# First tiles, gate products, digit rounds and one spread matmul rearranged in a three-stage kernel

### Which function is being tuned?

```python
def _attn_ref(q, k, v):                      # 4 x 8 heads x 768 x 64
    for t in range(S):
        state = gamma * state + k_t (outer) v_t
        y[:, :, t] = scale * (q_t @ state)
def _moe_ref(x, w_gate, w1, w2):             # 8 experts, cap = 384
    logits = x @ w_gate
    for idx in argsort(-logits.flatten()):
        tok, e = idx // E, idx % E
        if assigned[tok] >= 0 or counts[e] >= cap:
            continue
        assigned[tok] = e; counts[e] += 1
    out[rows of e] = relu(x[rows of e] @ w1[e]) @ w2[e]
def _moe2_ref(x, w_in, w_out):               # 512 -> 2048 -> 512
    return elu(x @ w_in) @ w_out
```

### What was edited?

Six things change.

- Start: the table for q is loaded one place earlier, one more warm-up matmul comes behind the first scores, the third tile too has its next scores behind it, and the inter-tile product comes ahead of the wait for the masked scores. The shared weights' loads are spread over tiles 4 to 21 in place of 1 to 21.
- Gate: three groups of four matmuls (24, 16 and 8 columns) in place of four (16, 16, 8, 8), and one reduce in place of a copy and an add.
- Set-up copies on VectorE: from tile 6 alone to tiles 6 to 9, the large one in two halves.
- Rounds: 12 x tiles are transposed in the eight rounds, 4 behind them, with dummy matmuls in between.
- First matmuls of expert 0: ordered so that the products with the high part come first.
- Wide spread, 56 times: a matmul of 128 columns in place of 8, which takes two VectorE operations out of the search behind it and puts one ahead of it; and the transposes of the next expert's rows come in pairs ahead of a step's matmuls.

```diff
-SLOT_LINKS = 80
+SLOT_LINKS = 72
+    RAMP = 3
+    FEATURES = [n for n in range(4, TILES - 2) if n % CPB or n == 3 * CPB]
...
+            sp.dma_start(tables[:, at - n_const:n_tables], consts[:, at:at + DM]).then_inc(q_table_ld, 16)
             load_qk(1)
-            sp.dma_start(tables[:, at - n_const:n_tables], consts[:, at:at + DM]).then_inc(q_table_ld, 16)
...
                 high, middle, low = x_parts[n % 2]
-                for part, have in ((high, xt_h), (middle, xt_m)):
+                for part, have, width in ((high, xt_h, 3 * E), (middle, xt_m, 2 * E), (low, xt_l, E)):
                     pe.wait_ge(have, n + 1)
                     for j in range(KT):
-                        mm(bank[6][:, 0:2 * E], part[:, j, :], w_gate_hm[:, j, :], start=(part is high and j == 0), stop=False)
-                for j in range(KT):
-                    mm(bank[6][:, 0:E], high[:, j, :], w_gate_l[:, j, :], start=False, stop=False)
-                pe.wait_ge(xt_l, n + 1)
-                for j in range(KT):
-                    last = mm(bank[6][:, 0:E], low[:, j, :], w_gate_hm[:, j, 0:E], start=False, stop=(j == KT - 1))
+                        last = mm(bank[6][:, 0:width], part[:, j, :], w_gate_parts[:, j, 0:width], ...
...
             score(0)
-            for n in range(2):
+            warm_up(1)
+            for n in range(RAMP):
+                if n == RAMP - 1:
+                    pe.wait_ge(gate_ok, 1)
+                    gate(n - 2)
                 attend(n)
                 add_state(n)
                 score(n + 1)
-            for n in range(2, TILES):
+            for n in range(RAMP, TILES):
...
             def spread_wide(n):
                 pe.wait_ge(full_ok, n + 1)
-                mm(bank[6][:, SUMS], same_digit[:, :], tally[:, :], start=True, stop=True).then_inc(bc_done, 1)
+                mm(bank[6][:, SUMS], ones_h[:, :], tally_e[:, :, :].rearrange("p e t -> p (e t)"),
+                   start=True, stop=True).then_inc(bc_done, 1)
...
+            def up_first():
+                ...
+                for j in range(KT):
+                    pe.wait_ge(xT_hi, j + 1)
+                    mm(o, high[:, j, :], xT[0][:, j, :], start=(j == 0), stop=False)
+                    mm(o, low[:, j, :], xT[0][:, j, :], start=False, stop=False)
+                for j in range(KT):
+                    pe.wait_ge(xT_lo, j + 1)
+                    last = mm(o, high[:, j, :], xT[1][:, j, :], start=False, stop=(j == KT - 1))
...
                     if more and d >= 0:
                         transpose_slot(j + 1, j * (32 * TB) + 16 * TB, d)
+                        transpose_slot(j + 1, None, d + 1)
                     up(g + i, i, j)
                     if more and i == N1 + 1:
                         count_wide(n + 7)
-                    if more and d >= 0:
-                        transpose_slot(j + 1, None, d + 1)
...
+            moved = 8
             for n in range(DIGITS):
                 count(n)
-                spread(n)
-                transpose_x(8 + 2 * n)
-                transpose_x(9 + 2 * n)
+                keep_clock(1, P)
+                if n % 2 == 0:
+                    spread(n)
+                    transpose_x(moved)
+                    keep_clock(1, 2 * P)
+                    moved += 1
+                else:
+                    transpose_x(moved, end=1)
+                    spread(n)
+                    transpose_x(moved, first=1)
+                    transpose_x(moved + 1)
+                    moved += 2
+            transpose_x(moved)
             totals(0)
-            keep_clock(2)
+            transpose_x(moved + 1)
+            transpose_x(moved + 2)
+            keep_clock(1)
             bases(0)
+            transpose_x(moved + 3)
             keep_clock(2)
...
-                link(vec.tensor_copy(lg_second[:, :], logits[:, E:2 * E]))
-                vec.scalar_tensor_tensor(out=lg[:, n, :], in0=logits[:, 0:E], scalar=0.0,
-                                         in1=lg_second[:, :], op0=ALU.add, op1=ALU.add).then_inc(lg_ev, 1)
+                vec.tensor_reduce(lg[:, n, :], bank[6][:, 0:3 * E].rearrange("p (z e) -> p e z", e=E), AX, ALU.add).then_inc(lg_ev, 1)
...
-                    vec.tensor_reduce(tally[:, :], own[:, :, :].rearrange("p c e -> p e c"), AX, ALU.add).then_inc(full_ok, 1)
+                link(vec.tensor_reduce(tally, own[:, :, :].rearrange("p c e -> p e c"), AX, ALU.add))
+                vec.tensor_tensor(tally_e[:, :, :], tally.unsqueeze(2).broadcast_to([P, E, NT]),
+                                  const("digit_of").unsqueeze(1).broadcast_to([P, E, NT]),
+                                  ALU.mult).then_inc(full_ok, 1)
...
-                link(vec.tensor_reduce(most[:, :], bank[6][:, SUMS], AX, ALU.max))
-                link(vec.tensor_scalar(half_ok[:, :], most[:, 0:1].broadcast_to([P, 32]), float(CAP), 0.5, ALU.is_ge, ALU.mult))
-                link(vec.transpose(half_oks[:, :], half_ok[:, :]))
-                link(vec.tensor_reduce(n_digit[:, :], half_oks[:, :], AX, ALU.add))
+                link(vec.tensor_reduce(most[:, :], bank[6][:, SUMS].rearrange("p (e t) -> p t e", e=E), AX, ALU.max))
+                link(vec.tensor_scalar(n_ok[:, :], most[:, :], float(CAP), None, ALU.is_ge, ALU.add, accum_out=n_digit[:, :]))
...
                 if n == 6:
                     dve.wait_ge(c_ld, 16)
                     vec.memset(ones_b[:, :], 1.0)
-                    vec.tensor_copy(same_digit[:, :], const("same_digit"))
+                    vec.memset(ones_h[:, :], 1.0)
                     vec.memset(free[:, :], 1.0)
-                    vec.tensor_copy(iota_first, const("iota").unsqueeze(2).broadcast_to([P, P, TPG]))
+                if n in (7, 8):
+                    q = slice(P // 2 * (n - 7), P // 2 * (n - 6))
+                    vec.tensor_copy(iota_first[:, q, :], const("iota")[:, q].unsqueeze(2).broadcast_to([P, P // 2, TPG]))
+                if n == 9:
                     vec.tensor_copy(payload[:, :, 0:1].rearrange("p t o -> p (t o)"), const("token"))
                     link(vec.tensor_copy(lower_b[:, :], const("lower")))
```

More of the change, by code:

```diff
@@ L59, in shape_tables @@
         "tile_of": (s[:, None] // NT == np.arange(P // NT)[None, :]) * 1.0,
-        "same_digit": (s[:, None] % NT == s[None, :] % NT) * 1.0,
+        "digit_of": (s[:, None] % NT == np.arange(NT)[None, :]) * 1.0,
         "decay": decay[:, by_half].reshape(P, -1),
@@ L116, in build @@
     LOADS = 4
+    RAMP = 3
+    FEATURES = [n for n in range(4, TILES - 2) if n % CPB or n == 3 * CPB]
     RING = 8
     EARLY = TILES - 4
-    assert CPB - 2 == N2 // B and D == 64 and H * D == DM == 512 and N1 == 8 and N2 == 16 and TB == 3 and TILES % SET == 0
+    assert CPB - 2 == N2 // B and D == 64 and H * D == DM == 512 and N1 == 8 and N2 == 16 and TB == 3 and TILES % SET == 0 and len(FEATURES) == N2 and TILES == 8 + 3 * DIGITS // 2 + 4
     x_rows = nc.dram_tensor("x_rows", [N, DM], F32, kind="Internal").ap()
@@ L164, in build @@
         x_parts = [[sb_early(f"x_part{r}{z}", [P, KT, P], BF16) for z in "hml"] for r in range(2)]
-        w_gate_hm = sb_early("w_gate_hm", [P, KT, 2 * E], BF16)
-        w_gate_l = sb_early("w_gate_l", [P, KT, E], BF16)
+        w_gate_parts = sb_early("w_gate_parts", [P, KT, 3 * E], BF16)
         w_gate_rest = sb_early("w_gate_rest", [P, KT, E])
@@ L183, in build @@
         h_pos = [sb(f"h_pos{r}", [P, CAP]) for r in range(2)]
-        lg_second = sb("lg_second", [P, E])
+        act_warm = sb("act_warm", [P, E])
         lg = sb("lg", [P, TILES, E])
@@ L200, in build @@
         own = sb("own", [P, SET, E])
[L201 to L205, removed]
+        tally_e = sb("tally_e", [P, E, NT], F16)
+        ones_h = sb("ones_h", [P, P], F16)
+        most = sb("most", [P, NT])
         n_ok = sb("n_ok", [P, NT])
@@ L285, in build @@
         COUNTS = slice(128, 128 + SET * E)
-        SUMS = slice(320, 320 + E)
+        SUMS = slice(320, 320 + E * NT)
+        TALLY = slice(448, 448 + E)
         block = ctx.enter_context(nc.Block())
@@ L306, in feature_tile @@
         def feature_tile(n):
-            return n - n // 4 - 1 if n % 4 and n < TILES - 2 else None
+            return FEATURES.index(n) if n in FEATURES else None
         def xT_bank(n):
@@ L436, in attend @@
                 pe.wait_ge(kv_ld[n % LOADS], 16 * (n // LOADS + 1))
-                pe.wait_ge(masked, 2 * (n + 1))
                 wait(pe, xt_l, n - 1)
@@ L446, in attend @@
                            skip_group_check=True)
+                pe.wait_ge(masked, 2 * (n + 1))
                 for h in range(H):
@@ L452, in attend, with transpose_x @@
                 last.then_inc(av_done, 1)
-            def transpose_x(n):
+            def transpose_x(n, first=0, end=KT):
                 pe.wait_ge(xt_sb, n + 1 if n < TILES - 1 else TILES + 1)
                 wait(pe, x_ev, n - 3)
-                for j in range(KT):
+                for j in range(first, end):
```

(65 more changed lines are left out.)

### What does the profiler show before the change?

How to read it: one execution, slowest core, us unless ns; L and a number is a source line. 1 busy time by engine, 2 the same in 40 slices (tenths; PEclk the granted TensorE clock), 3 DMA queues, 4 the chain that set the end, 5 groups by cost and what they waited for, 6 DMA issues and landing times.

```text
span 999.6 us, 19133 instructions
## 1 busy us (share of the span) xinstructions
PE 978.5 (98%) x6710; PEld 881.6 (88%) x6710; DVE 614.1 (61%) x1542; ACT 520.7 (52%) x1065; POOL 376.2 (38%) x300
## 2 busy tenths in 40 slices
PE   7999989999999999999999999999999999999997
PEld 6899858989998899888998899899989998899996
DVE  4866766576567756675667656765576566742322
ACT  2667624456445553556355645564455536563653
POOL 3667112243423443243424342444234333434332
PEclk9999999999999999999999999999999999999998
DMA  8888458041004100230005000410041003200000
GB/s 319 311 288 310 153 177 295 1 169 32 31 0 164 35 30 1 81 119 0 31 1 198 0 31 0 168 31 31 0 168 31 31 0 113 86 0 32 1 1 31
DMA packets 33063, 87.65 MB, mean 88 GB/s; under 512 B 2944, under 2 KB 3968, under 8 KB 33024
## 3 DMA queue, kind: packets, MB, share of 16 engines
q1 hardware_dynamic: 29184, 74.54, 20.6%
q0 software_dynamic: 3840, 12.59, 3.9%
HBM read 74.53 MB, written 12.58 MB: 87 GB/s over the span
## 4 chain that ended last, share of the span: by engine, by line
PE 94%; DVE 3%; DMA 1%; issue 1%; ACT 0%; POOL 0%; POOLq 0%; SPq 0%; DVEq 0%
PE bank L590 14%; PE bank L592 13%; PE bank L591 13%; PE bank L616 9%; PE bank L615 9%; PE bank L614 9%; PE bank L604 5%; PE bank L606 5%; PE bank L605 4%; PE bank L449 2%; PE bank L418 2%; PE bank L445 2%; PE bank L459 1%; PE bank L571 1%; PE bank L430 1%
## 5 line engine op out<-in xcount | busy, mean ns | idle before, releaser
L590 PE MATMUL bank<-sb_yTh,sb_w_in_h 128*128 128x384 f32 x512 | 176.9, 346 | 0.0
L592 PE MATMUL bank<-sb_yTh,sb_w_in_l 128*128 128x384 f32 x512 | 172.3, 337 | 0.0
L591 PE MATMUL bank<-sb_yTl,sb_w_in_h 128*128 128x384 f32 x512 | 171.9, 336 | 0.0
L1347 POOL TENSOR_TENSOR sb_wb0l<-sb_w_out_raw,sb_wb0h 128x512 fp32r<-128x512 f32 x64 | 91.0, 1421 | 169.0 <-ACT sb_wb0h L714 169.0
L1347 POOL TENSOR_TENSOR sb_wb1l<-sb_w_out_raw,sb_wb1h 128x512 fp32r<-128x512 f32 x63 | 86.7, 1377 | 179.8 <-ACT sb_wb1h L714 179.7
L1127 DVE SCALAR_TENSOR_TENSOR bank<-bank,sb_h_pos 128x384 f32<-128x384 f32 x128 | 72.2, 564 | 85.4 <-ACT bank L809 82.3
L805 ACT ACTIVATE sb_h_neg<-bank 128x384 f32<-128x384 f32 x128 | 62.7, 489 | 78.1 <-PE bank L592 77.4
L590 PEld LDWEIGHTS bank<-sb_yTh,sb_w_in_h 128*128 128x128 f32 x512 | 96.4, 188 | 2.5
L591 PEld LDWEIGHTS bank<-sb_yTl,sb_w_in_h 128*128 128x128 f32 x512 | 96.3, 188 | 2.4
L592 PEld LDWEIGHTS bank<-sb_yTh,sb_w_in_l 128*128 128x128 f32 x512 | 96.1, 188 | 0.0
L1347 POOL TENSOR_TENSOR sb_wb1l<-sb_w_raw,sb_wb1h 128x512 fp32r<-128x512 f32 x32 | 41.4, 1294 | 91.8 <-ACT sb_wb1h L714 91.8
(11 more groups left out here) (279 smaller groups left out, 2607.6 us busy)
## 6 DMA issues: line engine op xcount, KB each, us to landing
sb_w_raw<-in_moe_w SPq DMA_DIRECT2D x14, 2048.0 KB, 10.5
sb_qk_in<-in_qk SPq DMA_DIRECT2D x24, 512.0 KB, 6.5
sb_kv_in<-in_kv SPq DMA_DIRECT2D x24, 512.0 KB, 5.4
sb_w_in_raw<-in_w_in SPq DMA_DIRECT2D x16, 256.0 KB, 5.5
sb_w_out_raw<-in_w_out SPq DMA_DIRECT2D x16, 256.0 KB, 10.0
x_rows<-sb_scores SPq DMA_DIRECT2D x12, 256.0 KB, 2.6
sb_w_raw<-in_moe_w SPq DMA_DIRECT2D x4, 512.0 KB, 3.9
sb_w_raw<-in_moe_w SPq DMA_DIRECT2D x2, 1024.0 KB, 8.7
```

Of the source, the lines that this page charges most:

```text
L590: mm(o, high[:, j, :], a[0][:, j, :], start=(j == 0), stop=False)
L591: mm(o, high[:, j, :], a[1][:, j, :], start=False, stop=False)
L592: last = mm(o, low[:, j, :], a[0][:, j, :], start=False, stop=(j == KT - 1))
L1347: gp.tensor_tensor(wb[i % 2][1][:, :], raw, wb[i % 2][0][:, :].bitcast(F32), ALU.subtract).then_inc(wb_lo, 1)
```

### What were the times without the change?

| what | value |
|---|---|
| time, median of 3 runs | 999.72 us (995.4 to 999.8) |
| profiled execution: its own time | 1001.43 us |
| its span in the trace | 999.6 us |
| TensorE matmul busy | 978.5 us, 98% |
| VectorE, ScalarE, GpSimd busy | 614.1, 520.7, 376.2 us |
| chain that ended last | TensorE 94%, VectorE 3%, DMA 1%, issue 1% |
| mean granted clock of TensorE | 0.994 |
| TensorE busy, 0 to 25 us | 18.44 of 25 us |
| TensorE busy, 120 to 140 us | 16.03 of 20 us |
| TensorE busy, 250 to 340 us | 89.99 of 90 us |

### Faster or slower?

New time over old: 0.9924, so faster.

The changed kernel takes 990.21 us (median of 7 runs, 988.04 to 992.41) against 999.72 us before (7 runs, 995.27 to 1000.76): a ratio of 0.9924, with an interval of 0.9900 to 0.9947, so 5.3 to 10 us less. The profiled execution after took 992.41 us with a span of 990.5 us, the slowest of its seven; the profiled execution before took 1001.43 us, some 4 us above those later medians.

What follows compares the result with a forecast made beforehand. TensorE was taken to bound the kernel nearly everywhere. Savings of 2.5, 2.3, 3, 0.5, 0.5 and 0.5 (paired transposes) less 2.8 us for wide spreads gave 6.5 us, so 993.2 us, range 988 to 999.

Steps and rivals of the forecast that it cites:

- The start: First attention tiles: an earlier q table and less idling save the 1.42 us wait and about 1 us of slow stretch, 2.5 us.
- The gate: Attention tiles: the four matmuls that go cost 0.10 us from start to start; over 23 tiles 2.3 us saved.
- The set-up copies: VectorE during attention: copies spread over four tiles fit its slack, so the next TensorE tiles aren't late; some 3 us saved.
- The rounds: Eight rounds: leaving transposes are replaced by dummies of similar length, masks ready hardly before they end; about 0.5 us saved.
- the first matmul of expert 0: Start of expert 0: its first matmuls no longer wait for the low part; 0.5 us saved.
- The wide spread: Slots: 128 columns for 8 add 0.05 us to each of 56 spreads, 2.8 us lost; the shorter search gains nothing.

### Why was the prediction right, and which of its terms were not?

**The outcome.** Forecast were 993.2 us, 988 to 999, and most likely faster by over 0.5%; measured are 990.21 us after 999.72, 0.76% less. The main cause was forecast in kind and undersized: the kernel is faster because TensorE gets through the first attention tiles sooner. Its sixth tile starts at 29.6 us in place of 36.8, which is 7.2 of the 9.2 us between the two spans; 8.2 us are there when the experts begin. That is one trace of each kernel. The one of before (1001.43 us) is some 4 us above the medians of its later runs (997.4 and 996.8), so it is not shown how much of the 7.2 us an ordinary run of the kernel before loses; against those medians the change gains 7.2 and 6.6 us, close to the 6.5 that were forecast.

**The start was put at 2.5 us (plus 0.4 for its share of the gate); it gave 7.2.** I counted the 1.42 us wait in the second tile, which I laid on the q table (where it stays, in two other runs, it ends with the masked scores), and 1 us of slow clock. The changes work together more than that. Put back one at a time in the changed kernel, they delay the sixth tile by 1.7 us (second warm-up out), 1.4 us (old order of the first tiles) and 3.8 us (early weight loads back); taken out singly such delays need not add up. The warm-up is what brings the clock up: in the six traces that have it the first tile's product with v takes 1.09 us, in the two without it 1.97. The part that I had put at nothing in the start is the largest: with the weights loaded from the first tiles on, ScalarE waits 2.60 us for a weight tile, in its program order ahead of the state copy, TensorE waits 1.87 us for the state, and the matmuls behind that wait run at the lower clock (the product with v takes 1.97 us, not 1.09). In the kernel before ScalarE has no such wait: by the time that it comes to the weight tile, at 24.5 us, the tile is there. Where only the warm-up was added to the kernel before, the clock rose at 7.2 us and not at 21.7, but the sixth tile came only 2.4 us earlier, because TensorE then waited 1.71 us for the state and the clock fell again; in the time no gain could be measured (996.80 us against 997.38, ratio 0.9993, interval 0.9968 to 1.0018).

In the median times each of the three parts, taken alone, is worth about 1 us to 1.6 us (991.38, 991.27 and 991.78 us against 990.2), less than the spread of the runs, and the 990.2 was not measured beside them: the times do not show the parts. What is shown by the traces is where each acts and how late the sixth tile comes. By the first count of the search these three kernels are 2.3, 2.6 and 2.5 us behind the changed kernel's attention in a trace without a fall of the clock (104.2 us).

**The gate: the 0.10 us per tile behind the 2.3 us was right.** Four matmuls went from each tile, and the undisturbed tiles follow each other at 3.97 us in place of 4.07; the gate was not put back alone. More than its share was taken back in the later tiles: from the tenth to the last tile the changed kernel is 0.4 us longer, although 14 gates should have given 1.4. TensorE waits there 0.9 us for the state and 1.0 us for VectorE's logits and low part. Most of it comes from the weight loads that left the first tiles: with them back there, and nothing else changed, the stretch takes 52.8 us in place of 54.1, and the waits of 0.55 us for the state and of 0.74 us for the logits are gone.

**The set-up copies: about 3 us fits the stretch, but at most some 1.8 us of it are the copies themselves.** From the sixth to the tenth tile the trace went from 18.5 to 14.6 us, about 3.5 us beyond the gate. The kernel before had there a late tile, with 1.21 us of waiting for VectorE's logits behind the copies, and a granted clock of 0.66 from 48 to 53 us. With only the warm-up added to it, the cast took 1.61 us again and the wait 1.18, but the clock stayed up and the stretch took 16.6 us: the late tile came 5.91 us behind the one ahead of it, where its neighbours follow at 4.06. So the copies cost at most about 1.8 us there, and the other 1.8 us were a fall of the clock that does not come each time. With the copies back in one tile of the changed kernel it took 990.47 us, but in that run the large cast took 0.53 us, not 1.61, and did not delay anything.

**The rounds: forecast 0.5 us shorter, they got 0.9 us longer** (18.8 against 17.9 us to the totals). I took the dummies for no longer than the transposes that they replace, which is so, but a dummy or a piece of a transpose now stands ahead of each spread too, where TensorE had waited only 0.26 us: in the timelines most rounds take 2.23 to 2.27 us from count to count, in place of 2.14. All six changed kernels take 18.8 us here. From the totals to the first matmul of expert 0 the changed kernel takes 1.3 us less, where I had 0.5; which of the changes there gave it was not tested.

**The wide spread: forecast 2.8 us lost, it cost nothing.** This was the wrong step in the sum, with the start. From start to start the matmul of 128 columns takes 0.04 us, as that of 8 did, and the matmul behind it is 0.08 us longer in both; the eight slots take 847.2 us, 847.7 with the narrow spread put back alone, 848.2 before. The Trainium skill (TensorE: Matmul & The Clock Gate, "Wait — 56ns, not 53.3ns?") gives 55.6 ns from start to start at 128 columns back to back and a floor of about 25 ns for small ones; by that my estimate would have been 1.7 us for 56 spreads, and the 0.04 us in both traces does not bear it out.

**What wasn't in the sum:** the granted clock fell behind the last attention tile of the profiled run, 0.62 from 98 to 107 us, and that stretch to the first count took 8.9 us in place of 6.1. TensorE had waited 0.74, 0.24 and 0.35 us just before. Other runs have the same waits and no fall there; with the narrow spread, which acts in the slots, the first count came at 104.2 us, not 107.2. So one trace of a kernel like this can be some 3 us off another by the clock alone. The two large errors, 4.3 us too little at the start and 2.8 us too much in the slots, point the same way; this fall (2.9), the later tiles (1.8) and the rounds (1.4) point the other way. That the sum came close is in part luck: errors of several us cancelled.

### What carries over to other kernels?

When TensorE starts slowly, look at what it would wait for at full pace before pricing an earlier clock: add the wait that comes next in the program order of each feeding engine, because a faster engine uncovers it; behind waits of 1.71 and 1.87 us the clock fell again here, behind one of 1.42 us it did not, and behind one of 1.2 us it fell in one trace and not in another. Loads that are needed only much later should not stand, in the queue of an engine that also feeds the critical one, ahead of that feed; but look at what they meet in their new place (here 3.8 us won in the first tiles, 1.3 us lost in the later ones). A tiny matmul between large ones may cost the same at 8 as at 128 columns, so width can be traded for vector operations there: read its cost from start to start, and that of the matmul behind it too.

### What did the runs show of the hardware?

The same cast to 128x768 fp16 took 1.61 us in the kernel before and 0.53 us with the copies in one tile of the changed kernel. In the timeline of GpSimd before, its own products run all through it (cast from 42.56 us); in the other run the cast starts at 34.85 us between a product that ends at 34.30 and one that starts at 35.41. Timeline of GpSimd, before and then with the copies in one tile:

```profile
42.47 1.28 POOL L1308 TENSOR_TENSOR sb_q_dec<-sb_qk_in,sb_tables 128x512 f32<-128x512 f32 x1
43.70 1.37 POOL L1296 TENSOR_TENSOR sb_k_dec<-sb_kv_in,sb_tables 128x512 f32<-128x512 f32 x1
```

```profile
33.27 1.03 POOL L1322 TENSOR_TENSOR sb_k_dec<-sb_kv_in,sb_tables 128x512 f32<-128x512 f32 x1
35.41 1.30 POOL L1339 TENSOR_TENSOR sb_w_in_l<-sb_w_in_raw,sb_w_in_h 128x512 fp32r<-128x512 f32 x1 [1.11 <-ACT sb_w_in_h L741]
```

The Trainium skill (SBUF — State Buffer, "Who interferes with whom", on the shared port pair of VectorE and GpSimd) says that a cast of VectorE in a mode that uses both ports and an operation of GpSimd block each other for a whole instruction; the two lengths agree with that, though no run here shows the mode. The cast of 24 columns behind the large one took 1.02 us before and 0.18 us in the other run. Half of the large cast took 0.96 and 0.92 us in the changed kernel, with GpSimd at work, so spreading it over two tiles did not make it shorter in sum. A product of VectorE over 160 columns, too, took 1.28 us beside a product of GpSimd and 0.33 us with GpSimd idle, once the weight loads that keep GpSimd busy late were back in the first tiles.
